# Masks of q's products on GpSimd and 26 small products ahead of the first state chain

### What does this kernel compute?

```python
for t in range(S):
    y[:, :, t] = np.einsum('bhd,bhde->bhe', q[:, :, t], state)
    v_old = np.einsum('bhde,bhd->bhe', state, k_n[:, :, t])
    state = state + bt[:, :, :, None] * np.einsum('bhd,bhe->bhde', k_n[:, :, t], vt - v_old)
x = (x @ w_a) * (x @ w_b) @ w_out           # first layer, 384 -> 1536 -> 384
h = x @ w_in                                # second layer, 384 -> 2048 -> 384
out = (np.maximum(h, 0) + alpha * np.minimum(h, 0)) @ w_out2
```

### Which lines change?

The masks of the second half of the heads, both chunks, move from VectorE to GpSimd, four operations in a row ahead of the first weight product (WS). ScalarE copies chunk 0's products out of their bank too, after chunk 1's. HY waits for VectorE's mask and for GpSimd's two, each with a semaphore of its own. After the second GC, 26 products of two columns (T) stand in TensorE's stream ahead of the products GG of chunks 2 and 3.

```diff
--- before.py
+++ after.py
@@ -142,7 +142,8 @@
         y0_full, y0_free = sem("y0_full"), sem("y0_free")
         sp_full, sp_free, su_ok = sem("sp_full"), sem("sp_free"), sem("su_ok")
         dgp_ok = sem("dgp_ok")
-        gk_full, gk_free, gq_full, pt0_ok = sem("gk_full"), sem("gk_free"), sem("gq_full"), sem("pt0_ok")
+        gk_full, gk_free, gq_full = sem("gk_full"), sem("gk_free"), sem("gq_full")
+        pt0_ok, ptp_ok = sem("pt0_ok"), sem("ptp_ok")
         gm_ok, pm_ok, gc_ok = sem("gm_ok"), sem("pm_ok"), sem("gc_ok")
         dg_ok, dgv_ok, solve, low_ok = sem("dg_ok"), sem("dgv_ok"), sem("solve"), sem("low_ok")
 
@@ -214,17 +215,18 @@
         seq += [("LT", 1, 0), ("LT", 1, 1), ("LV", 0), ("LV", 1), ("LK", 1)] + [("WL", n) for n in range(RG)] + [("VS", 0), ("VS", 1)]
         seq += [("F", 3)] * 12 + [("SQ", 0), ("KS", 0), ("SQ", 1), ("KS", 1), ("KN", 0), ("KI", 0)]
         seq += [("GK", 0), ("GE", 0, 0), ("GE", 0, 1), ("DG0", 0), ("GK", 1), ("GE", 1, 0), ("GE", 1, 1), ("DG0", 1), ("IN", 0)]
-        seq += [("GQ", 0), ("GQ", 1), ("LOW", 0, EB), ("GC",), ("GG", 2, 0), ("LOW", 0, BB), ("GG", 3, 0), ("GG", 2, 1), ("GG", 3, 1)]
+        seq += [("GQ", 0), ("GQ", 1), ("LOW", 0, EB), ("GC", 1), ("GC", 0), ("GG", 2, 0), ("LOW", 0, BB), ("GG", 3, 0), ("GG", 2, 1), ("GG", 3, 1)]
+        seq += [("T",)] * 26
         for n in range(4, 16):
             seq += [("F", 3, R16 + n)] * {10: 2, 11: 2, 12: 3, 13: 3, 14: 4, 15: 4}.get(n, 1)
         for n in range(1, ROWS + 1):
             seq += [("ROW", 0, n)]
         seq += [("XT", 0)] + [("F", 3, ROWS)] * 5
 
-        seq += [("PT", 0, 0, 0), ("PT", 0, 1, 0)]
-        beside0 = {(0, "H2"): [("PT", 0, 1, 1), ("SQ", 2)], (0, "H3"): [("KS", 2)], (0, "HY"): [("XL", 0, 0, T)],
-                   (1, "H1"): [("PT", 1, 0, 0), ("WS", 0)], (1, "H2"): [("PT", 1, 1, 0), ("WS", 1), ("SQ", 3)],
-                   (1, "H3"): [("PT", 1, 1, 1), ("WS", 2)], (1, "H4"): [("KS", 3), ("KN", 1), ("WS", 3), ("WT", 0), ("WT", 1)]}
+        seq += [("PT", 0, 0, 0)] + [("PT", c, 1, h) for c in range(2) for h in range(2)]
+        beside0 = {(0, "H2"): [("SQ", 2)], (0, "H3"): [("KS", 2)], (0, "HY"): [("XL", 0, 0, T)],
+                   (1, "H1"): [("PT", 1, 0, 0), ("WS", 0)], (1, "H2"): [("WS", 1), ("SQ", 3)],
+                   (1, "H3"): [("WS", 2)], (1, "H4"): [("KS", 3), ("KN", 1), ("WS", 3), ("WT", 0), ("WT", 1)]}
         for c, kinds in enumerate((("H2", "H3", "H4", "HS", "HY"), ("H1", "H2", "H3", "H4", "HY", "HS"))):
             for kind in kinds:
                 seq += [(kind, c)] + [("F", 0, 1)] * (2 * (kind not in ("HS", "HY"))) + beside0.get((c, kind), [])
@@ -547,6 +549,9 @@
                             pe.wait_ge(sp_free, 4)
                         pe.wait_ge(solve, st[2] + 1)
                     pe.matmul(bank[st[1]][:, :], warm[:, 0:P], warm[:], start=True, stop=True)
+                elif kind == "T":
+                    pe.wait_ge(gc_ok, 1)
+                    pe.matmul(bank[3][:, 0:2], warm[:, 0:P], warm[:, 0:2], start=True, stop=True)
                 elif kind == "H1":
                     c = st[1]
                     p, e = divmod(c, 2)
@@ -611,8 +616,8 @@
                     p, e = divmod(c, 2)
                     if c < 2:
                         pe.wait_ge(vinit, 3)
-                        pe.wait_ge(gc_ok, 1)
-                        pe.wait_ge(pt0_ok, 3 * c + 3)
+                        pe.wait_ge(pt0_ok, c + 1)
+                        pe.wait_ge(ptp_ok, 2 * c + 2)
                         pe.wait_ge(y0_free, 2 * c)
                         bk = y0_bank
                     else:
@@ -802,10 +807,11 @@
                                  ).then_inc(low_ok, 1)
                 elif kind == "GC":
 
+                    c = st[1]
                     act.wait_ge(gq_full, 2)
-                    src = g0_bank[3][:, :].rearrange("p (w t) -> p w t", t=T)
+                    src = g0_bank[2 * c + 1][:, :].rearrange("p (w t) -> p w t", t=T)
                     for h in range(2):
-                        ins = act.copy(kq0[tok(1, h), 1, 3 + h], src[tok(1, h)])
+                        ins = act.copy(kq0[tok(1, h), c, 3 + h], src[tok(1, h)])
                     ins.then_inc(gc_ok, 1)
                 elif kind == "GG" and st[1] < 4:
 
@@ -1080,20 +1086,12 @@
 
                     dve.wait_ge(gk_free, 4)
                     other_blocks(dve, 1).then_inc(dgv_ok, 1)
-                elif kind == "PT":
-                    _, c, hf, h = st
+                elif kind == "PT" and st[2] == 0:
+                    c = st[1]
                     dve.wait_ge(gq_full, c + 1)
                     dve.wait_ge(consts, MASKS)
-                    src = g0_bank[2 * c + hf][:, :].rearrange("p (w t) -> p w t", t=T)
-                    if hf == 0:
-                        ins = dve.tensor_tensor(pt(c)[:], src, upper[:, 0].unsqueeze(1).to_broadcast([P, UH, T]), ALU.mult)
-                    else:
-                        if c:
-                            dve.wait_ge(gc_ok, 1)
-                        t = tok(1, h)
-                        ins = dve.tensor_tensor(kq0[t, c, 3 + h], kq0[t, c, 3 + h] if c else src[t],
-                                                upper[t, 1].unsqueeze(1).to_broadcast([T, UH, T]), ALU.mult)
-                    ins.then_inc(pt0_ok, 1)
+                    src = g0_bank[2 * c][:, :].rearrange("p (w t) -> p w t", t=T)
+                    dve.tensor_tensor(pt(c)[:], src, upper[:, 0].unsqueeze(1).to_broadcast([P, UH, T]), ALU.mult).then_inc(pt0_ok, 1)
                 elif kind == "H1":
                     c = st[1]
                     dve.wait_ge(v_ok, c + 1)
@@ -1241,9 +1239,20 @@
                     pool.tensor_tensor(r_sb[:].rearrange("p f w d -> p (f w) d") if c == 0 else v_raw[:, c % 2], v_raw[:, c % 2],
                                        knorm[:, p % 2, j * U:j * U + U].unsqueeze(2).to_broadcast([P, U, D]),
                                        ALU.mult).then_inc(v_ok, 1)
+                elif kind == "PT" and st[2]:
+                    _, c, hf, h = st
+                    t = tok(1, h)
+                    pool.wait_ge(v_ok, 2)
+                    if 2 * c + h:
+                        pool.wait_ge(ptp_ok, 2 * c + h)
+                    pool.wait_ge(gc_ok, 1 if c else 2)
+                    pool.tensor_tensor(kq0[t, c, 3 + h], kq0[t, c, 3 + h], upper[t, 1].unsqueeze(1).to_broadcast([T, UH, T]),
+                                       ALU.mult).then_inc(ptp_ok, 1)
                 elif kind == "WS":
                     n = st[1]
                     r = n % RG
+                    if n == 0:
+                        pool.wait_ge(ptp_ok, 4)
                     pool.wait_ge(hi_ok, n + 1)
                     pool.tensor_tensor(w_lo[:, r], w_raw[:, r], w_hi[:, r].bitcast(F32), ALU.subtract
                                        ).then_inc(lo_ok, 1)
```

### What does the profiler show before the change?

One profiled execution on the slowest core, in us unless ns is written; L12 is line 12 of the kernel. 1 busy time (PEld: TensorE's weight loads), 2 busy tenths in 40 slices (PEclk: granted clock), 3 DMA queues, 4 the chain that ended last, 5 costly groups with the idle time before them and its releaser, 6 DMA issues.

```text
span 1008.0 us, 23133 instructions
## 1 busy us (share of the span) xinstructions
PE 983.6 (98%) x9815; PEld 826.7 (82%) x9823; DVE 557.9 (55%) x883; ACT 374.1 (37%) x698; POOL 111.3 (11%) x109
## 2 busy tenths in 40 slices
PE   5789999999999999999999999999999999999998
PEld 3568878897888898888888787889788888888898
DVE  7969764565765444676344485445477443322433
ACT  3355345552324342324343322434231433312433
POOL 4136554450000010000001000001000000000000
PEclk7899999999999999999999999999999999999999
DMA  9258889787965566975558786556656456766662
GB/s 194 103 167 280 287 274 287 240 317 233 272 195 149 169 204 204 243 215 170 163 161 254 193 249 182 158 156 216 195 182 187 143 158 200 223 192 196 192 189 79
DMA packets 88117, 203.34 MB, mean 202 GB/s; under 512 B 11568, under 2 KB 31152, under 8 KB 87536
## 3 DMA queue, kind: packets, MB, share of 16 engines
q1 hardware_dynamic: 87584, 201.56, 65.9%
q10 hardware_dynamic: 432, 0.30, 0.1%
HBM read 166.04 MB, written 31.46 MB: 196 GB/s over the span
## 4 chain that ended last, share of the span: by engine, by line
PE 94%; DVE 4%; issue 1%; DMA 1%; ACT 0%; SPq 0%; DVEq 0%
PE bank L477 29%; PE bank L478 28%; PE bank L479 28%; PE bank L535 2%; PE bank L560 1%; PE bank L650 1%; PE bank L604 1%; PE bank L591 1%; PE bank L588 1%; PE bank L585 1%; DMA kq<-in_kq_dram 1%; PE bank L629 1%; PE bank L633 0%; DVE prod L992 0%; DVE prod L983 0%
## 5 line engine op out<-in xcount | busy, mean ns | idle before, releaser
L893 ACT CAST g_hi<-g_sb 128x512 fp32r<-128x512 f32 x168 | 104.2, 620 | 243.1 <-DVE g_sb L1172 152.9
L477 PE MATMUL bank<-x_hi,w_two 128*128 128x512 f32 x432 | 169.8, 393 | 0.0
L478 PE MATMUL bank<-x_lo,w_two 128*128 128x512 f32 x432 | 168.5, 390 | 0.0
L479 PE MATMUL bank<-x_hi,w_two 128*128 128x512 f32 x432 | 168.2, 389 | 0.0
L1177 DVE SCALAR_TENSOR_TENSOR g_sb<-f_sb,neg_alpha,e_sb 128x512 f32<-128x512 f32 x96 | 75.7, 789 | 165.7 <-ACT f_sb L888 165.6
L1183 DVE TENSOR_TENSOR g_lo<-g_sb,g_hi 128x512 fp32r<-128x512 f32 x168 | 121.2, 721 | 68.2 <-ACT g_hi L893 67.9
L477 PE MATMUL bank<-w_two,g_hi 128*128 128x384 f32 x384 | 130.8, 341 | 0.0
L479 PE MATMUL bank<-w_two,g_lo 128*128 128x384 f32 x384 | 128.8, 335 | 0.0
L478 PE MATMUL bank<-w_two,g_hi 128*128 128x384 f32 x384 | 128.6, 335 | 0.0
L1172 DVE TENSOR_TENSOR g_sb<-e_sb,bank 128x512 f32<-128x512 f32 x72 | 49.5, 687 | 137.2 <-PE bank L479 137.0
L477 PE MATMUL bank<-m_hi,w_two 128*128 128x512 f32 x288 | 115.9, 402 | 0.0
(11 more groups left out here) (126 smaller groups left out, 1353.6 us busy)
## 6 DMA issues: line engine op xcount, KB each, us to landing
w_two<-split_scratch SPq DMA_DIRECT2D x340, 384.0 KB, 3.5
split_scratch<-w_two SPq DMA_DIRECT2D x68, 384.0 KB, 4.4
v_raw<-in_v_dram SPq DMA_DIRECT2D x12, 384.0 KB, 4.3
out_dram<-o_sb SPq DMA_DIRECT2D x23, 192.0 KB, 3.4
kq<-in_kq_dram SPq DMA_DIRECT2D x10, 384.0 KB, 5.7
k_raw<-in_kr_dram SPq DMA_DIRECT2D x5, 768.0 KB, 5.4
w_ring<-in_win_dram SPq DMA_DIRECT2D x16, 192.0 KB, 4.5
w_ring<-in_wout_dram SPq DMA_DIRECT2D x16, 192.0 KB, 3.6
```

The costliest lines, as they stand in the source:

```text
L477: pe.matmul(dst, lhs_hi, rhs_hi, start=start, stop=False)
L478: pe.matmul(dst, lhs_hi, rhs_lo, start=False, stop=False)
L479: return pe.matmul(dst, lhs_lo, rhs_hi, start=False, stop=stop)
L893: act.copy(g_hi[:, j % GR], g_sb[:, j % GR]).then_inc(gh_ok, 1)
```

### What were the times without the change?

| | |
|---|---|
| time, median of 3 runs | 1008.83 us (1007.97 to 1009.44) |
| the profiled execution's own time | 1009.9 us |
| its span | 1008.0 us |
| TensorE busy (matmul) | 983.6 us, 98% |
| VectorE busy | 557.9 us, 55% |
| ScalarE busy | 374.1 us, 37% |
| GpSimd busy | 111.3 us, 11% |
| chain that ended last | PE 94%, DVE 4%, issue 1%, DMA 1% |

### What did the forecast say?

The first chunks' chain before the expert layers, where VectorE and TensorE release each other, was taken as the bound. Terms -0.28 - 0.5 + 0.1 = -0.7 us gave 1008.1 us, range 1006.6 to 1009.8, no change by the 0.2% bound.

### Did it help?

About level: a run takes 0.45% more time than it did.

The changed kernel takes 1013.4 us (median of 4 runs, 1013.06 to 1013.98); the kernel before, run beside it, 1009.1 us (1007.97 to 1009.44). The ratio is 1.0045, with a 95% interval of 1.0028 to 1.0063: slower by some 4.3 us, outside the range that was forecast. The profiled execution took 1013.21 us, its span is 1011.3 us, against 1009.9 and 1008.0 us before.

What follows compares the result with a forecast made beforehand.

Steps and rivals of the forecast that it cites:

- the term for the border: Chunk 1's HY: TensorE's 0.89 us standstill moves 52 instructions ahead into u_sb's products, the su wait hiding 0.2 to 0.9: -0.5 us.
- a stall of 0.9 us near 180 us: TensorE's stall near 180 us: its going away with the shift was needed in addition for faster by over 0.2%.
- its way to slower: Later GG products or short ones in an idle stretch delay the clock's rise; chain stages 0.9 us longer each, about 1012 us.
- The masks: Chunk 0, between H2 and the copy to w_sb: mask on GpSimd lets the copy begin at about 42.75, -0.28 us.
- The small products: Ahead of GG: 26 products take 1.4 to 2.9 us, hold GG by about 1.5, mostly absorbed by later waits; charged 0.1 us.

### Why was the prediction wrong, and where it was right?

**The cause.** The forecast was 1008.1 us, 0.7 us under the kernel before; measured were 1013.4 us, 4.3 us above it (ratio 1.0045). The 26 small products alone account for it: put alone into the kernel before, they made it 1013.8 us against 1008.9 (ratio 1.0049); with them taken out of the changed kernel it took 1009.2 us (ratio 0.9999). Their own 0.85 us is free. They shift the borders of TensorE's instruction stream, which come every 124 small products or so, and at the new places the instructions are not there in time: in the chain of the second chunk of 64 tokens (its stages in order are H1, H2, H3, H4, HY, HS) the stalls add up to 3.56 us (0.36 in H1, 1.12 in H3, 2.08 in HY) in place of 0.89, and another of 0.72 us stands in a later H1. Behind the 2.08 us stall the granted clock fell from 1.00 to 0.50 until about 66 us, which made the last two stages ahead of the expert layers 1.1 us longer. That the stalls belong to borders is shown by their place: with 13, 20 and 26 products put in, the cut in HY came 4, 11 and 17 products ahead of the end of the same group of 32, and at each stall a packet of the instruction queue moved 2.2 to 3.1 us before TensorE went on.

| kernel | median us | ratio | stalls at borders ahead of the expert layers, us, profiled execution | first H2 to first expert product, us, profiled execution |
|---|---|---|---|---|
| before | 1008.85 | | 0.89 | 24.3 |
| masks moved, no products | 1009.16 | 0.9999 | 0.85 | 24.0 |
| masks moved, 13 products | 1010.44 | 1.0013 | 0.4 + 1.71 | 25.3 |
| masks moved, 20 products | 1011.39 | 1.0028 | 0.89 + 1.15 | 25.1 |
| masks moved, 26 products (the change) | 1013.4 | 1.0045 | 0.36 + 1.12 + 2.08 | 27.8 |
| the change, large transfers held back | 1011.81 | 1.0030 | 1.02 + 1.12 + 1.81 | 28.3 |
| 26 products alone | 1013.78 | 1.0049 | 1.02 + 0.85 + 0.42 + 1.48 | 28.8 |
| masks moved, 48 products | 1015.53 | 1.0057 | 0.34 + 0.59 + 1.74 + 1.91 | 32.6 |

Each ratio is against the kernel before as run beside that kernel (1009.1 us for the change, 1008.44 for 20 and 48 products, 1008.85 for the others). The profiled execution was the fastest of its kernel with 20 products and the slowest with 48 products and with the transfers held back, so these three rows compare with the others only roughly.

**The step that failed** is the term for the border: "it falls into the products of u_sb, ahead of a wait for su, which hides some 0.2 to 0.9 of it: minus 0.5 us". The place was right: the cut is behind the 15th of those 32 products, at 59.82 us. The size was wrong, in three ways, the first of them an assumption for which the prediction gave no measurement. It took the 0.89 us for a property of a border that moves along with it; it is what is left of a fetch when TensorE gets there, and at the new place 2.08 us were left. It took one border, where all behind the insertion move together, and two that had hidden themselves came to light in H1 and H3 (0.36 and 1.12 us, with H3's stage longer by 1.33). And it counted on the wait for su, an operand that VectorE makes, to hide 0.2 to 0.9 us: before, that wait was 0.17 us; now su was there at about 60.2 us, and TensorE's next product came only at 61.90. So the term was put at -0.5 us and measured about +2.6 us in the chain (+1.33 + 2.06 - 0.86, and 0.1 of H1), before any clock. The prediction also held that a stall of 0.9 us near 180 us might go with the shift; it was no border but a wait for VectorE, of 0.81 us at 181.07, and is there in the changed kernel too, with 0.81 us at 184.38.

**The clock.** The prediction had a fall of the clock as its way to slower, but by a delayed rise at 34 us. In the two traces the rise did come some 1.6 us later, at about 35.6 us, ahead of the chain, and cost nothing. The fall that cost came behind the stall itself: after 2 us in which TensorE did nothing, its 64 products of HS took 1.46 us and not 0.86, and the 16 picking products 3.42 and not 2.89. An outcome near 1012 us stood in the text as the strongest way to slower, but at the end of another mechanism; that it lies near the measured time is luck.

**The masks.** That term was right in mechanism and size: forecast -0.28 us, and the stage from H2 to H3 of chunk 0 shrank from 1.91 to 1.67 us, in the changed kernel and with the masks moved alone. GpSimd's four masks took 5.46 us, not the 4 that were reckoned by size, and were done at 47.07, ahead of HY's first product at 48.27. In the time of the whole kernel 0.24 us cannot be seen.

**The small products.** They were priced at 1.4 to 2.9 us and put ahead of the products GG of chunks 2 and 3, and the waits of the warming products behind were to take them up, all but 0.1 us. They stand behind GG, take 0.85 us, and delayed nothing; the 0.1 us was harmless, but the diff was misread. The waits counted on were 1.8 us in the trace of the kernel before (0.33, 0.18, 0.24, 0.23 and 0.85), not 1.5.

**What stays open.** Why a fetch is back in time at one border and not at another. The large transfers aren't needed for it: with the stores of split weights and the loads of v held back, TensorE still stood for 1.81 us in HY, with a DMA share of 0.00 from 61 to 62 us. Nor does the place alone set the size: in three kernels with 26 products the cut in HY lies behind the same product, and its stall was 2.08, 1.81 and 0.42 us. From the packet of the fetch to TensorE's next product it was 2.2 to 3.1 us at every stall; what varies more is when the packet moves. After a stall at a border the next one came 1.0 to 4.5 us behind the product with which TensorE went on, mostly 2 to 4; in the kernel before, where the borders up to H4 of chunk 1 hardly stall, it came 0.7 to 1.2 us behind the crossing. That kernel took 3.6 to 4.2 us from border to border there, and 3.0 us up to its one stall; in the changed kernel the stretch up to the stall in H1 took 2.9 us (all of these are estimates: crossings without a stall are counted back in steps of 124 products). So a late packet and a quick stretch both let TensorE run dry, and that one stall makes the next packet late is likely but not shown. A theory that it depends on how many products of the group are left was tried with 20 and 48 products and missed: forecast 1012.5 to 1013.5 and 1009 to 1010 us, measured 1011.4 and 1015.5. No kernel was run with some 124 products put in, which would leave the borders where they were and would be the direct test. The share of the stalls in the whole 4.3 us is read from one execution of each kernel; only the sum, by taking the products out and putting them in alone, is settled by repeated runs.

### What carries over to other kernels?

A stream of many small products can run out of instructions: look for a group of like products that the timeline cuts in two with "issue" as the releaser, and count the distance to the next cut. Anything put in or taken out ahead moves every such border behind it, so an edit that looks free on its own stretch has to be priced over all borders in small products behind it (here one stall of 0.72 us stands at 167.75 us, more than 125 us behind the products put in), and the length of an old stall says nothing about the stall at a new place. A stall in such a chain costs more than itself where the granted clock falls behind it, as it did here behind 2.08 and 1.81 us; behind the 1.71 us with 13 products it stayed at 1.00.

### What did the runs show of the hardware?

- A packet of 16.3 KB of the instruction queue moved 2.2 to 3.1 us ahead of the first product behind the stall, with the DMA engines full (share 1.02) or idle (0.00).
- The granted clock fell from 1.00 to 0.50, the lower of its two levels (1.2 GHz), about 1 us after TensorE went on behind 2.08 us of idle time, and came back at about 66.4 us; TensorE had worked without a break since 61.90. The Trainium skill, "TensorE: Matmul & The Clock Gate", Part 1, describes a clock gate set by how busy TensorE has been recently, with these two levels as its two states; the windows here agree.
- GpSimd's four masks of 64x512, with both operands in SBUF, took 1.37 us each (5.46 / 4), where VectorE took 0.69 and 1.09 for the same two masks of chunk 1 in the kernel before; VectorE's own operations beside GpSimd's masks kept their times (0.56 for the copy, 1.02 for H3's two differences).
